# A new order of a head's work in attention, and the guard of the sums as a bias of ScalarE's copy

### What is the reference?

```python
# attention, for each of 4 x 8 heads (576 queries, head dimension 64)
scores = scale * np.matmul(q, k.transpose(0, 1, 3, 2))
cum = np.cumsum(np.maximum(s, 0.0), axis=-1)
bias = -(cum[:, :, :, None] - cum[:, :, None, :])
scores = np.where(causal, -1000000000.0, scores + np.minimum(bias, 0.0))
scores = scores - np.max(scores, axis=-1, keepdims=True)
attn = np.exp(scores)
attn = attn / (np.sum(attn, axis=-1, keepdims=True) + 1e-09)
x = np.matmul(attn, v)              # then heads side by side: (4, 576, 512)
# first layer
xn = (x - mu) / np.sqrt(var + 1e-06) * g_ln
x = x + np.maximum(xn @ w_ch1, 0.0) @ w_ch2
# second layer
u = x + (x.transpose(0, 2, 1) @ U @ V).transpose(0, 2, 1)
out = u + np.maximum(u @ w_ch1, 0.0) @ w_ch2
```

### What does the change do?

It changes the order of the steps of a head in the three lists of TensorE, ScalarE and VectorE. The guard of 1e-9 is no longer added by VectorE: ScalarE's copy of the product becomes an Identity with a bias that is 1e-9 in the row of the sums and zero in the others, and the reciprocal reads PSUM. The copy's padding columns are set to 1 instead of 0, and the first part of the product waits for one tile's remainder instead of all five.

```diff
--- before.py
+++ after.py
@@ -166,6 +166,7 @@
             x_head = sbuf("x_head", [P, QT, D], F32, small)
             neg_max = sbuf("neg_max", [P, QT], F32, small)
             inv_sum = sbuf("inv_sum", [P, QT, 1], F32, small)
+            sum_eps = sbuf("sum_eps", [DV, 1], F32, small)
             k_los = [sbuf(f"k_lo{p}", [P, S], F32R, small) for p in range(2)]
             pad = sbuf("pad", [P, 352], F32, small)
             pt_los = [sbuf("pt_lo0", [P, pt_cols], F32R, small), pt_lo1]
@@ -230,7 +231,7 @@
         pt_done, pt_hi_done, pt_lo_done = sem("pt_done"), sem("pt_hi_done"), sem("pt_lo_done")
         ot_done, ot_copied = sem("ot_done"), sem("ot_copied")
         ox_done, x_head_done = sem("ox_done"), sem("x_head_done")
-        sum_eps_done, inv_done = sem("sum_eps_done"), sem("inv_done")
+        eps_set, inv_done = sem("eps_set"), sem("inv_done")
 
 
         raw_loaded = [sem(f"raw_loaded{a}") for a in range(2)]
@@ -626,12 +627,13 @@
 
                 u = 2 * m + p
                 if a == 0:
-                    pe.wait_ge(pt_lo_done, QT * u + QT)
+                    pe.wait_ge(pt_lo_done, QT * u + 1)
                     pe.wait_ge(v_split, u + 1)
 
                     wait(pe, x_head_done, u)
                 else:
 
+                    pe.wait_ge(pt_lo_done, QT * u + QT)
                     pe.wait_ge(ot_copied, 2 * u + 1)
                 begin, end = PARTS[a:a + 2]
                 tiles = -(-end // P)
@@ -654,23 +656,22 @@
 
             def head_alone(m, p, first=False, more=True, final=False):
                 scores(m, p, 2)
+                scores(m, p, 3)
+                transpose_probs(m, p, 0)
                 if not first:
                     times_values(*before(m, p), 0)
-                transpose_probs(m, p, 0)
-                scores(m, p, 3)
+                scores(m, p, 4)
                 transpose_probs(m, p, 1)
-                scores(m, p, 4)
                 if not first:
                     times_values(*before(m, p), 1)
                 transpose_probs(m, p, 2)
                 if not final:
                     scores(*after(m, p), 0)
+                    scores(*after(m, p), 1)
                 transpose_probs(m, p, 3)
                 if not first:
                     transpose_out(*before(m, p))
                 transpose_probs(m, p, 4)
-                if not final:
-                    scores(*after(m, p), 1)
 
             def up_plain(g):
 
@@ -854,6 +855,7 @@
             act.wait_ge(mask_done, 1)
             nc.scalar.activation(mask_b[:], mask[:], ACT.Copy).then_inc(const_b_done, 1)
             act.wait_ge(pads_done, 1)
+            act.wait_ge(eps_set, 1)
 
             def exponential(m, p, i):
                 u, w = 2 * m + p, width(i)
@@ -874,30 +876,30 @@
                 if a == 0:
 
                     wait(act, ox_done, u)
-                nc.scalar.activation(ot[:, PARTS[a]:PARTS[a + 1]], ps_x[0:DV, 0:PARTS[a + 1] - PARTS[a]], ACT.Copy).then_inc(ot_copied, 1)
+                nc.scalar.activation(ot[:, PARTS[a]:PARTS[a + 1]], ps_x[0:DV, 0:PARTS[a + 1] - PARTS[a]],
+                                     ACT.Identity, bias=sum_eps[:]).then_inc(ot_copied, 1)
 
             def head_alone(m, p, first=False, more=True, final=False):
-                probs_high(m, p, 0)
                 if not first:
                     out_copy(*before(m, p), 0)
+                probs_high(m, p, 0)
                 exponential(m, p, 2)
+                exponential(m, p, 3)
                 probs_high(m, p, 1)
-                exponential(m, p, 3)
+                exponential(m, p, 4)
                 if not first:
                     out_copy(*before(m, p), 1)
                 probs_high(m, p, 2)
                 if final:
                     weights_high(0)
+                if not final:
+                    exponential(*after(m, p), 0)
+                    exponential(*after(m, p), 1)
                 probs_high(m, p, 3)
-                exponential(m, p, 4)
                 if final:
                     for t in range(2):
                         scale_input(0, 0, t)
-                if not final:
-                    exponential(*after(m, p), 0)
                 probs_high(m, p, 4)
-                if not final:
-                    exponential(*after(m, p), 1)
 
             def scale_input(n, half, t):
                 act.wait_ge(centred_done, rows_before(n) + 2 * half + t + 1)
@@ -1033,9 +1035,11 @@
                 nc.vector.memset(prob[p][:, S:SP_PAD], 0.0)
             for a in range(2):
                 nc.vector.memset(v2[:, :, a, D:DV].bitcast(F32), 0.0)
-            nc.vector.memset(ot[:, S:SP_PAD], 0.0).then_inc(pads_done, 1)
+            nc.vector.memset(sum_eps[:], 0.0)
+            nc.vector.memset(ot[:, S:SP_PAD], 1.0).then_inc(pads_done, 1)
             dve.wait_ge(pads_done, 1)
             nc.vector.memset(v2[:, :, 0, D:D + 1].bitcast(F32), 1.0).then_inc(ones_done, 1)
+            nc.vector.memset(sum_eps[D:D + 1], 1.0e-9).then_inc(eps_set, 1)
             dve.wait_ge(s_loaded, 16)
             nc.vector.tensor_scalar(s_rows[:], s_rows[:], 0.0, UNSCALE, ALU.max, ALU.mult).then_inc(s_pos_done, 1)
             dve.wait_ge(s_pos_done, 1)
@@ -1067,9 +1071,7 @@
                 u = 2 * m + p
                 dve.wait_ge(ox_done, u + 1)
                 sums = ps_x[:, 0:QT * DV].rearrange("p (t d) -> p t d", d=DV)[:, :, D:D + 1]
-                nc.vector.tensor_scalar(inv_sum[:], sums, 1.0e-9, None, ALU.add).then_inc(sum_eps_done, 1)
-                dve.wait_ge(sum_eps_done, u + 1)
-                nc.vector.reciprocal(inv_sum[:], inv_sum[:]).then_inc(inv_done, 1)
+                nc.vector.reciprocal(inv_sum[:], sums).then_inc(inv_done, 1)
 
             def out_scale(m, p):
                 u = 2 * m + p
@@ -1083,23 +1085,22 @@
                 bias_and_max(m, p, 2)
                 probs_low(m, p, 0)
                 bias_and_max(m, p, 3)
+                bias_and_max(m, p, 4)
                 probs_low(m, p, 1)
-                bias_and_max(m, p, 4)
-                probs_low(m, p, 2)
                 if not more and not final:
                     dve.wait_ge(gain_loaded, 16)
                     normalise(0, 0)
+                if not final:
+                    bias_and_max(*after(m, p), 0)
+                    bias_and_max(*after(m, p), 1)
+                probs_low(m, p, 2)
                 if final:
                     weights_low(0)
-                if not final:
-                    bias_and_max(*after(m, p), 0)
-                probs_low(m, p, 3)
                 if not first:
                     invert_sums(*before(m, p))
                     out_scale(*before(m, p))
+                probs_low(m, p, 3)
                 probs_low(m, p, 4)
-                if not final:
-                    bias_and_max(*after(m, p), 1)
 
             def normalise(n, half):
```

### What does the profiler show before the change?

One profiled execution on the slowest core, in us unless ns is written; L12 is line 12 of the kernel. 1 busy time (PEld: TensorE's weight loads), 2 busy tenths in 40 slices (PEclk: granted clock), 3 DMA queues, 4 the chain that ended last, 5 costly groups with the idle time before them and its releaser, 6 DMA issues.

```text
span 1124.4 us, 19788 instructions
## 1 busy us (share of the span) xinstructions
PE 1056.5 (94%) x6776; PEld 918.4 (82%) x6776; DVE 744.6 (66%) x1543; ACT 493.6 (44%) x977; POOL 449.3 (40%) x473
## 2 busy tenths in 40 slices
PE   5888888888798999999999999999999999999998
PEld 4666666667587888899889888889888988988887
DVE  4666666666557867867857867885865766765533
ACT  4565656566434444434344433643423433423321
POOL 6776767667204533333323323332332323332100
PEclk9899989899799999999999999999999999999999
DMA  6654444455152222231222253342142223233131
GB/s 220 202 144 142 130 126 139 131 144 167 54 152 76 79 91 76 75 113 58 94 94 75 76 171 111 119 145 94 57 128 98 75 82 125 75 95 110 59 124 46
DMA packets 117860, 122.90 MB, mean 109 GB/s; under 512 B 44000, under 2 KB 84960, under 8 KB 117792
## 3 DMA queue, kind: packets, MB, share of 16 engines
q1 hardware_dynamic: 117792, 121.99, 34.8%
HBM read 103.01 MB, written 18.95 MB: 108 GB/s over the span
## 4 chain that ended last, share of the span: by engine, by line
PE 84%; DVE 7%; ACT 5%; issue 2%; DMA 1%; POOL 0%; DVEq 0%; SPq 0%; POOLq 0%; ACTq 0%
PE ps_up L706 9%; PE ps_up L708 9%; PE ps_up L707 9%; PE ps_acc L753 6%; PE ps_acc L752 6%; PE ps_acc L754 6%; PE ps_s L753 5%; PE ps_s L752 5%; PE ps_s L754 5%; DVE pt_lo L1062 3%; PE ps_x L642 3%; PE ps_up L622 3%; PE ps_s L611 2%; PE ps_x L643 2%; PE ps_x L644 2%; ACT pt_hi L867 2%
## 5 line engine op out<-in xcount | busy, mean ns | idle before, releaser
L706 PE MATMUL ps_up<-z,w 128*128 128x256 f32 x896 | 255.4, 285 | 5.0 <-DVE z L1159 3.8
L708 PE MATMUL ps_up<-z,w 128*128 128x256 f32 x896 | 254.0, 284 | 0.0
L707 PE MATMUL ps_up<-z,w 128*128 128x256 f32 x896 | 254.0, 283 | 0.0
L546 POOL TENSOR_TENSOR w_f<-raw 128x256 f32<-128x256 f32 x64 | 66.2, 1034 | 408.9 <-DMA raw<-in_moe_w_ch 402.1
L706 PEld LDWEIGHTS ps_up<-z,w 128*128 128x128 f32 x896 | 171.7, 192 | 11.6 <-DVE z L1159 4.3
L707 PEld LDWEIGHTS ps_up<-z,w 128*128 128x128 f32 x896 | 171.9, 192 | 5.0
L708 PEld LDWEIGHTS ps_up<-z,w 128*128 128x128 f32 x896 | 172.3, 192 | 0.0
L752 PE MATMUL ps_acc<-w_hi,h 128*128 128x512 f32 x320 | 126.9, 397 | 2.1 <-DVE x_res L1185 2.1
L753 PE MATMUL ps_acc<-w_lo,h 128*128 128x512 f32 x320 | 126.8, 396 | 0.0
L754 PE MATMUL ps_acc<-w_hi,h 128*128 128x512 f32 x320 | 126.1, 394 | 0.0
L862 ACT ACTIVATE prob<-prob,neg_max 128x128 f32<-128x128 f32 (+4 forms) x160 | 92.9, 600 | 45.4 <-DVE neg_max L1055 44.2
(11 more groups left out here) (161 smaller groups left out, 2549.0 us busy)
## 6 DMA issues: line engine op xcount, KB each, us to landing
raw<-in_moe_w_ch SPq DMA_DIRECT2D x80, 512.0 KB, 3.6
qk_raw<-in_q SPq DMA_DIRECT2D x32, 288.0 KB, 2.8
qk_raw<-in_k SPq DMA_DIRECT2D x32, 288.0 KB, 3.2
cum_b<-cum_dram SPq DMA_DIRECT2D x32, 288.0 KB, 4.1
x_in<-x_dram SPq DMA_DIRECT2D x18, 512.0 KB, 4.5
u_dram<-x_in SPq DMA_DIRECT2D x9, 512.0 KB, 2.8
v_raw<-in_v SPq DMA_DIRECT2D x32, 128.0 KB, 2.2
w_f<-in_moe_w_ch SPq DMA_DIRECT2D x4, 1024.0 KB, 8.4
```

The lines of the kernel that those rows point to most:

```text
L546: pool.tensor_tensor(to[:, I5, 1], a21, a22, ALU.add).then_inc(s1_done, 1)
L706: nc.tensor.matmul(bank, w_hi, z_hi, start=(start and c == 0), stop=False, skip_group_check=True)
L707: nc.tensor.matmul(bank, w_hi, z_lo, start=False, stop=False, skip_group_check=True)
L708: last = nc.tensor.matmul(bank, w_lo, z_hi, start=False, stop=(stop and c == 1), skip_group_check=True)
```

### How fast was the old version?

| what | value |
|---|---|
| time, median of 3 runs (lowest to highest) | 1125.46 us (1124.86 to 1128.21) |
| the profiled execution, its own time | 1126.14 us |
| span in its trace | 1124.4 us |
| mean granted clock of TensorE | 0.974 |
| TensorE matmuls busy | 1056.5 us (94%) |
| VectorE, ScalarE, GpSimd busy | 744.6, 493.6, 449.3 us |
| chain that ended last: TensorE, VectorE, ScalarE | 84%, 7%, 5% |

### What happened to the run time?

New time over old: 0.991, so faster.

| what | before | after |
|---|---|---|
| time, median | 1125.16 us (4 runs, 1124.27 to 1128.21) | 1116.7 us (4 runs, 1115.19 to 1117.06) |
| ratio to before | | 0.991, 95% interval 0.9888 to 0.9932 |
| span in the trace | 1124.4 us | 1114.8 us |
| mean granted clock of TensorE | 0.974 | 0.969 |
| product with the values of head 30 divided by its sums, at | 297.5 us | 287.3 us |

What follows compares the result with a forecast made beforehand. TensorE was taken to pace attention before the change, a ScalarE and VectorE chain of 7.3 to 7.4 us a head after it. 1125.5 - 28 (loop) - 3 (clock) = 1094 us, range 1076 to 1110.

Steps and rivals of the forecast that it cites:

- What bounds the kernel: Attention: TensorE sets the pace, idle 1.13 us a head before the last transposes because the last exponential stands behind ScalarE's copies.
- 8.85 us a head: Attention before the change: a window of 230 us holding 26 heads, against 8.28 us a head at the full clock.
- the 0.57 us: Attention before the change: what the lowered clock, 0.93 over the window, adds to a head beyond 8.28 us.
- The bound of the new loop: Attention loop: of up to 1.26 us a head, a chain over ScalarE and VectorE leaves a gain of about 0.9 us.
- The chain of 7.3 to 7.4 us: ScalarE and VectorE: third score tile's exponential, first value copy, next head's exponentials; 7.3 to 7.4 us a head, TensorE 7.02.
- The clock: TensorE's granted clock in attention: with fewer idle gaps a little comes back, 3 us in all.
- The guard: VectorE: one operation of 0.15 us and its hand-over go, but nothing on TensorE waits for that directly.
- The sum: Whole kernel: 28 us over some 31 heads and 3 us from the clock off 1125.5 us, giving 1094 us.
- The side: Whole kernel: faster by over 0.3%, chance 0.86; within 0.3%, 0.05; slower, 0.09.
- the way to a slower kernel: Large value copy behind the last exponential delays output transposes and later copies, 0.3 us a head more: 1135 us; slower 0.09.

### Why was the prediction wrong?

Main cause: the new order made a head so short that a DMA load which had never been waited for began to pace the loop. With one call moved, so that this load (the running sums of the head after next) is issued ahead of those of v, q and k, the new kernel took 1079.4 us instead of 1116.7 us. In the old kernel the same move gave nothing (1127.4 against 1127.9 us, timed side by side).

- **What bounds the kernel.** The prediction said that TensorE sets the pace, idle for 1.13 us a head because the last exponential stood behind copies. That cause was right: with this one exponential moved ahead in the old kernel the idle time before the last transposes was gone, and the kernel took 1106.9 us. But there the idle time mostly moved. It came back as 1.16 us in front of the small product, which waits for VectorE's last remainder, and at the full clock a head became just 0.25 us shorter; the rest of the gain was clock. The prediction also started from 8.85 us a head, as 230 us over 26 heads. The starts of VectorE's divisions give 8.70 us, and 8.23 us at the full clock, so the clock cost 0.47 us a head and not the 0.57 us that it reckoned with.
- **The bound of the new loop.** This is the step that failed. The prediction put the bound at 7.3 to 7.4 us a head, for a chain over ScalarE and VectorE, and looked at the compute engines alone: it gave the loads no term. There is a second loop: the product's end, GpSimd's split of v, SyncE's issues of v, q and k, then the load of the sums with 4.0 us to land, then the first bias. From the product's end to that bias it takes 8.76 us. At 8.28 us a head, with the bias 1.5 us behind the next product's end, the old order had about a microsecond to spare (put last in SyncE's list, behind the stores of the head before, the load made the old kernel 5.9 us slower). The change shortened a head without waits to 6.74 us and also moved the bias to 0.8 us behind the product. That makes 7.54 us against 8.76 us, and in every second head the bias came 1.2 us late.
- **The chain of 7.3 to 7.4 us.** With the load early, heads took 7.28 us in the mean, but that agreement is luck. They alternated between 6.79 and 7.65 us. With the PSUM banks of the transposes dealt out anew the mean was 7.04 us, below what the chain was said to allow, and TensorE was busy for 13.80 of the 14.07 us of a pair. What stood between was in part a wait for a bank, and the rest of the loop is TensorE's own work, 6.90 us a head, which the prediction had put at 7.02 us.
- **The clock.** The prediction expected 3 us back from fewer gaps. The clock over the loop went the other way, from 0.93 to 0.89. Behind the late load TensorE stood idle for 1.43 us in one piece, since the first transpose of a pair shares its PSUM bank with the tile before and had to wait for VectorE's last remainder. In the 5 us behind that the granted clock was 0.66. Of the 2.66 us by which a pair of heads was longer than with the load early, 0.97 us were idle time and 1.69 us the same matmuls at a lower clock. Eleven useless matmuls put in that gap made the new kernel 17.8 us faster (1098.9 us), with a clock of 0.99 and the load issued as late as ever. The Trainium skill, "TensorE: Matmul & The Clock Gate", section "What's actually happening", says that the clock gate follows how busy TensorE has lately been; the traces agree (0.89 with the gap, 0.99 with it filled). But the sum of the idle time does not tell the clock: the old kernel with the last exponential ahead had TensorE idle for nearly as long in all (30.5 us of 230, against 33.7 us) at a clock of 0.98 instead of 0.93. What raised it there stays open.
- **The guard.** Forecast as worth nothing on TensorE's path, and so it is in the old order: 1.0007 of before (0.9995 to 1.0019). In the new order the addition stood on the path behind the late bias: put back there, it made TensorE's gap 1.63 us instead of 1.43 us in a pair that was read, and the kernel took 1120.6 instead of 1116.7 us. Of these 4 us the two intervals (0.9924 to 0.9964 and 0.9888 to 0.9932 of before) settle little.
- **The sum.** 28 us from the loop and 3 us from the clock were forecast. Over the 26 heads of the steady loop the pace went from 8.70 to 8.67 us, 0.7 us in all. The 8.5 us that were measured (9.6 us between the two profiled executions) came nearly whole from the ends of attention: 4.2 us up to head 2 and 5.4 us in the last two heads. Why the ends gained is not shown. With the load early the loop gave its part: 7.28 us a head, 1.42 x 26 = 37 us.
- **The side.** Faster was right, and the way to a slower kernel that was named (the large copy of the product behind the last exponential) did not come: the copy ended at 172.14 and the transposes of the output started at 172.70 without a wait.

### What carries over to other kernels?

Before a loop is made shorter, write down for each load when it is issued and what holds the issue up, when it lands and when it is first read; the difference is the slack, and a gain larger than the slack is cut off there. Move such loads to the head of the issuing list in the same change; "DMA: Bandwidth & Descriptors" of the Trainium skill, section "Rules for kernel authors", advises to issue early and wait late, and here the early issue was worth 37.3 us (1116.7 to 1079.4 us). When several buffers go round, look at the wrap-around too: the bank shared by the last tile of a pair and the first of the next gave the late load a second wait.

### What did the runs show of the hardware?

- Extra work can make the kernel faster: 11 matmuls of 288 columns in a gap of 1.4 us raised the granted clock over the loop from 0.89 to 0.99 and took 17.8 us off. In the old order a gap of 1.13 us a head went with a clock of 0.93, and with the last exponential ahead gaps of about 1.1 us a head, in another place, went with 0.98: the same amount of idle time can go with different clocks.
- ScalarE's copy of 66 x 512 from PSUM took 0.59 us as Copy and 0.69 us as Identity with a bias, and that of 66 x 64 went from 0.22 to 0.31 us. In the old order that cost no measurable time (1127.7 against 1127.1 us).
- SyncE took 2.6 us from the issue of v (173.23) to that of the running sums (`cum_b`, at 175.86, the fifth transfer), and the chain shows it waiting for nothing between: here a late place in the issuing list cost time by itself.
- The wait that a profile names can be the wrong one. Seven of twelve late biases were put down to TensorE, although each started 4.3 to 4.7 us after the issue of its load, like the five that were put down to the transfer.
